# Second network: seven block products instead of eight in the up projection, weight sums resident, w_out streamed

**Profile.** One profiled execution on the slowest core, in us unless ns is written; L12 is line 12 of the kernel. 1 busy time (PEld: TensorE's weight loads), 2 busy tenths in 40 slices (PEclk: granted clock), 3 DMA queues, 4 the chain that ended last, 5 costly groups with the idle time before them and its releaser, 6 DMA issues.

```text
span 1502.1 us, 24960 instructions
## 1 busy us (share of the span) xinstructions
PE 1483.3 (99%) x8553; PEld 1244.9 (83%) x8554; DVE 563.6 (38%) x1308; ACT 433.7 (29%) x805; POOL 120.6 (8%) x134
## 2 busy tenths in 40 slices
PE   8999998999999999999999999999999999999999
PEld 7999987888888888887888888888888888888887
DVE  6657765522225222224432232322223232232322
ACT  4445552311113211113432232222223222232222
POOL 3333321100000000000000000000000000000000
PEclk9999999999999999999999999999999999999999
DMA  9899837511111111113301010100101010010000
GB/s 201 208 220 221 179 92 250 182 44 47 42 42 42 42 42 42 45 68 99 112 8 50 1 56 0 56 0 0 56 0 56 0 52 4 0 56 0 28 0 28
DMA packets 151289, 100.33 MB, mean 67 GB/s; under 512 B 117084, under 2 KB 125440, under 8 KB 151232
## 3 DMA queue, kind: packets, MB, share of 16 engines
q1 hardware_dynamic: 142416, 71.77, 18.2%
q0 software_dynamic: 7952, 27.68, 5.1%
q10 hardware_dynamic: 864, 0.14, 0.1%
HBM read 68.71 MB, written 30.85 MB: 66 GB/s over the span
## 4 chain that ended last, share of the span: by engine, by line
PE 98%; DMA 1%; DVE 0%; ACT 0%; issue 0%; SPq 0%; POOL 0%; POOLq 0%; DVEq 0%; ACTq 0%
PE bank L1080 90%; PE bank L1262 2%; PE bank L1233 1%; PE bank L1098 1%; PE bank L1106 1%; PE bank L1130 1%; PE bank L1311 1%; PE bank L1089 0%; DMA y_in<-y_rows 0%; DMA y_rows<-y_sb,meta 0%; DMA x_sorted<-x_row,place_i 0%; DMA x_in<-x_sorted 0%; DVE xt_l L889 0%; DVE scores_sb L843 0%; ACT L557 0%
## 5 line engine op out<-in xcount | busy, mean ns | idle before, releaser
L1080 PE MATMUL bank<-x2t_h,w2nd 128*128 128x512 f32 x1152 | 378.0, 390 | 1.2 <-DVE x2t_l L1041 1.2
L1080 PE MATMUL bank<-w2nd,sq_h 128*128 128x512 f32 x1152 | 357.0, 391 | 0.0
L1048 DVE TENSOR_TENSOR sq<-relu 128x512 f32<-128x512 f32 x144 | 99.7, 692 | 520.2 <-ACT relu L695 520.1
L1080 PEld LDWEIGHTS bank<-x2t_h,w2nd 128*128 128x128 f32 x1152 | 216.9, 188 | 46.6 <-issue 1.4
L1080 PEld LDWEIGHTS bank<-w2nd,sq_h 128*128 128x128 f32 x1152 | 214.5, 188 | 45.8 <-issue 2.5
L695 ACT ACTIVATE relu<-bank 128x512 f32<-128x512 f32 x144 | 86.2, 599 | 552.7 <-PE bank L1080 552.7
L1080 PE MATMUL bank<-x2t_l,w2nd 128*128 128x512 f32 x576 | 224.6, 390 | 0.0
L1080 PE MATMUL bank<-w2nd,sq_l 128*128 128x512 f32 x576 | 224.3, 389 | 0.0
L1080 PEld LDWEIGHTS bank<-x2t_l,w2nd 128*128 128x128 f32 x576 | 108.5, 188 | 22.6
L1080 PEld LDWEIGHTS bank<-w2nd,sq_l 128*128 128x128 f32 x576 | 108.1, 188 | 22.7
L1080 PE MATMUL bank<-w_h,xt_h 128*128 128x512 f32 x296 | 120.2, 406 | 2.1 <-DVE xt_l L889 2.1
(11 more groups left out here) (156 smaller groups left out, 1614.6 us busy)
## 6 DMA issues: line engine op xcount, KB each, us to landing
x_in<-x_sorted SPq DMA_DIRECT2D x37, 260.0 KB, 2.6
y_in<-y_rows SPq DMA_DIRECT2D x36, 256.0 KB, 3.4
out<-out_sb SPq DMA_DIRECT2D x36, 256.0 KB, 2.1
qkv<-in_k SPq DMA_DIRECT2D x32, 256.0 KB, 3.6
qkv<-in_q SPq DMA_DIRECT2D x32, 256.0 KB, 4.6
qkv<-in_v SPq DMA_DIRECT2D x32, 256.0 KB, 4.9
w_raw<-in_moe_w POOLq DMA_DIRECT2D x4, 2048.0 KB, 11.2
w_raw<-in_moe_w SPq DMA_DIRECT2D x16, 256.0 KB, 4.5
```

Source lines behind the costliest of these rows:

```text
L1048: dve.tensor_tensor(sq[:, c % 2, :], relu2[:, c % 2, :], relu2[:, c % 2, :], ALU.mult).then_inc(sq_ready, 1)
L1080: return nc.tensor.matmul(*args, skip_group_check=True, **kw)
```

**Timings so far.**

| | before |
|---|---|
| median of 3 runs | 1503.77 us (1503.29 to 1506.88) |
| profiled execution, its own time | 1503.64 us |
| its span in the trace | 1502.1 us |
| granted TensorE clock, mean | 0.995 |
| TensorE busy | 1483.3 us (99%) |
| weight loads, in parallel with it | 1244.9 us (83%) |
| DVE busy | 563.6 us (38%) |
| ACT busy | 433.7 us (29%) |
| first up matmul of group 1 | 788.09 us |
| chain that ended last | 98% TensorE |

**Computes.**

```python
def reference(**kwargs):
    ...
    attn_out = _attn_ref(**attn_kwargs)          # 8 x 8 heads, 576 positions, 64 each, decayed scores, no softmax
    B, H, S, D = attn_out.shape
    x = np.ascontiguousarray(attn_out.transpose(0, 2, 1, 3)).reshape(B * S, H * D)     # 4608 x 512
    x = _moe_ref(x=x, **moe_kwargs)              # 8 experts, one for each token, 512 -> 1024 -> 512
    return _moe2_ref(x=x, **moe2_kwargs)

def _moe2_ref(x, w_in, w_out):                   # w_in 512 x 2048, w_out 2048 x 512
    h = np.maximum(x @ w_in, 0.0)
    return (h * h @ w_out).astype(np.float32)
```

**Modification.** Let a pair of chunks be hidden columns c and c + 1024 (128 each). The 512 inputs are cut into two halves, the 512 tokens of a group too, so that the up projection of a pair is a product of 2 x 2 blocks: w_in gives A11, A12, A21, A22 and the tokens give B11 to B22. Instead of eight block products of 256 x 128 x 256 there are seven, by the Winograd form of Strassen's identity:

- weight sums S1 = A21 + A22, S2 = S1 - A11, S3 = A11 - A21, S4 = A12 - S2, token sums T1 = B12 - B11, T2 = B22 - T1, T3 = B22 - B12, T4 = T2 - B21
- the products A11 B11, S2 T2, S3 T3, S1 T1, A12 B21, -A22 T4 and S4 B22, each of six matmuls with 256 columns (two input blocks, three split products)
- four results, of which one (C11) comes out of PSUM and three are completed on DVE from sums U2, U3

DVE computes the weight sums (three pairs during the expert network, five in group 0) and the token sums of each group, then ACT and DVE split all seven of each. That takes 112 KB a partition for w_in, so w_out no longer stays: its 16 chunks are loaded and split again in every group, two at a time. A group then has 336 matmuls of 256 columns in the up projection and, as before, 192 of 512 in the down projection. On TensorE the first five products of a pair stand ahead of the first down block of the pair before, the last two between its two down blocks. The output rows leave through two buffers instead of four, and the loops over groups are unrolled. Some buffers of the expert network move, and its first four tiles are unrolled. Removed lines are not shown here; they are functions of the kernel above.

```diff
--- before.py
+++ after.py
...
+        w_up = at("w_up", 0, [P, FPAIRS, 2, 7, KH, P], F32R)
+        xs = at("xs", 112, [P, 2, 7, KH, HALF], F32R)
+        t_raw = at("t_raw", 140, [P, KH, 4, HALF])
+        u_sb = at("u_sb", 148, [P, 2, HALF])
+        sq = at("sq", 150, [P, 4, HALF])
+        sq_h = at("sq_h", 154, [P, 2, 4, HALF], F32R)
+        sq_l = at("sq_l", 162, [P, 2, 4, HALF], F32R)
+        wout_raw = at("wout_raw", 170, [P, 2, DIM])
...
+            for g in range(GROUPS):
+                for i in range(KF2):
+                    load_wout(KF2 * g + i)
+                    if i == 1 and g == 0:
+                        load_late(EARLY)
+                        load_late(EARLY + 1)
+                    if i == 1 and g > 0:
+                        store_out(g - 1)
+                    if g == 0 and i in (6, 8, 10):
+                        load_late(EARLY + i // 2 - 1)
...
+            def w_high(c):
+                stage, mixed, arrived, value = stage_of(c)
+                act.wait_ge(arrived, value)
+                act.activation(w_up[:, c, 0, W_A11:W_A12 + 1].rearrange("p i k f -> p (i k) f"), stage[:, 0], ACT.Copy)\
+                   .then_inc(w_up_h, 1)
+                act.activation(w_up[:, c, 0, W_N22], stage[:, 1, KH:KD], ACT.Copy, scale=-1.0).then_inc(w_up_h, 1)
+                act.wait_ge(w_mixed, 4 * (c + 1))
+                act.activation(w_up[:, c, 0, W_S1:W_S4 + 1], mixed[:], ACT.Copy).then_inc(w_up_h, 1)
...
+            def xs_high(g, m, part):
+                if part == 0:
+                    act.wait_ge(t_step, 4 * (KH * g + m + 1))
+                    if g > 0:
+                        act.wait_ge(y_full, FPAIRS * g)
+                x1, x2 = (XT_NEXT if g else XT_FIRST)[m]
+                if part == 0:
+                    ins = act.activation(xs[:, 0, X_B11, m, :], x1[:, 0:HALF], ACT.Copy)
+                elif part == 1:
+                    ins = act.activation(xs[:, 0, X_T1:X_T4 + 1, m, :], t_raw[:, m], ACT.Copy)
+                else:
+                    ins = act.activation(xs[:, 0, X_B21:X_B22 + 1, m, :], x2[:].rearrange("p (a i) -> p a i", a=2), ACT.Copy)
+                ins.then_inc(xs_h_ready, 1)
+            def first_squares(q):
+                act.wait_ge(x_full, q + 1)
+                if q > 0:
+                    act.wait_ge(sq_l_ready, 2 * q)
+                act.activation(sq[:, C11, :], PXY[q % 2][0][:, 0:HALF], ACT.Relu).then_inc(relu_step, 1)
+                act.wait_ge(c22_ready, q + 1)
+                act.activation(sq[:, C22, :], sq[:, C22, :], ACT.Relu).then_inc(relu_step, 1)
+                act.wait_ge(relu_step, 2 * q + 2)
+                act.activation(sq[:, C11:C22 + 1, :], sq[:, C11:C22 + 1, :], ACT.Square).then_inc(sq_ready, 1)
+                squares_high(q, 0)
+            def squares_high(q, i):
+                act.wait_ge(sq_ready, 2 * q + i + 1)
+                if q >= 2 and i == 0:
+                    act.wait_ge(down_done, 2 * (q - 1))
+                act.activation(sq_h[:, q % 2, 2 * i:2 * i + 2, :], sq[:, 2 * i:2 * i + 2, :], ACT.Copy).then_inc(sq_h_ready, 1)
...
+            def w_mix(c):
...
+                s1, s2, s3, s4 = (mixed[:, i] for i in range(4))
+                dve.tensor_tensor(s1, a21, a22, ALU.add).then_inc(w_mixed, 1)
+                dve.tensor_tensor(s3, a11, a21, ALU.subtract).then_inc(w_mixed, 1)
+                dve.wait_ge(w_mixed, 4 * c + 1)
+                dve.tensor_tensor(s2, s1, a11, ALU.subtract).then_inc(w_mixed, 1)
+                dve.wait_ge(w_mixed, 4 * c + 3)
+                dve.tensor_tensor(s4, a12, s2, ALU.subtract).then_inc(w_mixed, 1)
+            def w_low(c):
...
+                dve.wait_ge(w_up_h, 3 * c + 2)
+                dve.tensor_tensor(w_up[:, c, 1, W_A11:W_A12 + 1].rearrange("p i k f -> p (i k) f"), stage[:, 0],
+                                  w_up[:, c, 0, W_A11:W_A12 + 1].rearrange("p i k f -> p (i k) f"), ALU.subtract)\
+                   .then_inc(w_up_l, 1)
+                dve.scalar_tensor_tensor(out=w_up[:, c, 1, W_N22], in0=stage[:, 1, KH:KD], scalar=-1.0,
+                                         in1=w_up[:, c, 0, W_N22], op0=ALU.mult, op1=ALU.subtract).then_inc(w_up_l, 1)
+                dve.wait_ge(w_up_h, 3 * c + 3)
+                dve.wait_ge(w_mixed, 4 * c + 4)
+                dve.tensor_tensor(w_up[:, c, 1, W_S1:W_S4 + 1], mixed[:], w_up[:, c, 0, W_S1:W_S4 + 1], ALU.subtract)\
+                   .then_inc(w_up_l, 1)
...
+            def wout_low(s):
+                dve.wait_ge(wout_h_ready, s + 1)
+                dve.tensor_tensor(wout_l[:, s % 2, :], wout_raw[:, s % 2, :], wout_h[:, s % 2, :], ALU.subtract)\
+                   .then_inc(wout_l_ready, 1)
+            def x_mix(g, m):
+                x1, x2 = (XT_NEXT if g else XT_FIRST)[m]
+                b11, b12, b21, b22 = x1[:, 0:HALF], x1[:, HALF:GROUP], x2[:, 0:HALF], x2[:, HALF:GROUP]
+                t1, t2, t3, t4 = (t_raw[:, m, i] for i in range(4))
+                s0 = 4 * (KH * g + m)
+                dve.wait_ge(x2_transposed, KH * g + m + 1)
+                if g > 0:
+                    dve.wait_ge(xs_l_ready, xs_count(g - 1, m, 1))
+                dve.tensor_copy(t3, b12).then_inc(t_step, 1)
+                dve.wait_ge(t_step, s0 + 1)
+                dve.tensor_tensor(t1, t3, b11, ALU.subtract).then_inc(t_step, 1)
+                dve.wait_ge(t_step, s0 + 2)
+                dve.tensor_tensor(t2, b22, t1, ALU.subtract)
+                dve.tensor_tensor(t3, b22, t3, ALU.subtract).then_inc(t_step, 1)
+                dve.wait_ge(t_step, s0 + 3)
+                dve.tensor_tensor(t4, t2, b21, ALU.subtract).then_inc(t_step, 1)
+            def xs_low(g, m, part):
+                x1, x2 = (XT_NEXT if g else XT_FIRST)[m]
+                dve.wait_ge(xs_h_ready, xs_count(g, m, part))
+                if part == 0:
+                    ins = dve.tensor_tensor(xs[:, 1, X_B11, m, :], x1[:, 0:HALF], xs[:, 0, X_B11, m, :], ALU.subtract)
+                elif part == 1:
+                    ins = dve.tensor_tensor(xs[:, 1, X_T1:X_T4 + 1, m, :], t_raw[:, m], xs[:, 0, X_T1:X_T4 + 1, m, :],
+                                            ALU.subtract)
+                else:
+                    ins = dve.tensor_tensor(xs[:, 1, X_B21:X_B22 + 1, m, :], x2[:].rearrange("p (a i) -> p a i", a=2),
+                                            xs[:, 0, X_B21:X_B22 + 1, m, :], ALU.subtract)
+                ins.then_inc(xs_l_ready, 1)
+            def first_sums(q):
+                px, py = PXY[q % 2]
+                u2, u3 = u_sb[:, 0], u_sb[:, 1]
+                dve.wait_ge(x_first, q + 1)
+                dve.tensor_copy(u3, px[:, 0:HALF]).then_inc(u3_ready, 1)
+                dve.wait_ge(u3_ready, 2 * q + 1)
+                dve.tensor_tensor(u2, u3, px[:, HALF:GROUP], ALU.add).then_inc(u2_ready, 1)
+                dve.wait_ge(u2_ready, q + 1)
+                dve.wait_ge(y_first, q + 1)
+                dve.tensor_tensor(u3, u2, py[:, 0:HALF], ALU.add).then_inc(u3_ready, 1)
+                dve.wait_ge(u3_ready, 2 * q + 2)
+                if q > 0:
+                    dve.wait_ge(sq_h_ready, 2 * q)
+                dve.tensor_tensor(sq[:, C22, :], u3, py[:, HALF:GROUP], ALU.add).then_inc(c22_ready, 1)
+            def squares_low(q, i):
+                dve.wait_ge(sq_h_ready, 2 * q + i + 1)
+                dve.tensor_tensor(sq_l[:, q % 2, 2 * i:2 * i + 2, :], sq[:, 2 * i:2 * i + 2, :],
+                                  sq_h[:, q % 2, 2 * i:2 * i + 2, :], ALU.subtract).then_inc(sq_l_ready, 1)
+            def last_squares(q):
+                py = PXY[q % 2][1]
+                dve.wait_ge(y_full, q + 1)
+                dve.tensor_tensor(sq[:, C21:C12 + 1, :], u_sb[:, 0:1].broadcast_to([P, 2, HALF]),
+                                  py[:].rearrange("p (a i) -> p a i", a=2), ALU.add).then_inc(c_mixed, 1)
+                dve.wait_ge(c_mixed, q + 1)
+                dve.scalar_tensor_tensor(out=sq[:, C21:C12 + 1, :], in0=sq[:, C21:C12 + 1, :], scalar=0.0,
+                                         in1=sq[:, C21:C12 + 1, :], op0=ALU.max, op1=ALU.mult).then_inc(sq_ready, 1)
...
+            for m in range(KH):
+                x_mix(0, m)
+            for m, part in xs_order(0):
+                xs_low(0, m, part)
+            wout_low(0)
+            for g in range(GROUPS):
+                q = FPAIRS * g
+                first_sums(q)
+                squares_low(q, 0)
+                last_squares(q)
+                squares_low(q, 1)
+                for p in range(FPAIRS - 2):
+                    wout_low(2 * (q + p) + 1)
+                    first_sums(q + p + 1)
+                    squares_low(q + p + 1, 0)
+                    if g == 0 and p + 2 >= EARLY:
+                        w_mix(p + 2)
+                    wout_low(2 * (q + p) + 2)
+                    last_squares(q + p + 1)
+                    squares_low(q + p + 1, 1)
+                    if g == 0 and p + 2 >= EARLY:
```

(185 more changed lines are left out.)

228 lines of the change are left out of this document (93 added, 135 removed).

**Effect.** Change in run time: +5.4%.

The changed kernel takes 1584.92 us (median of 4 runs, 1580.22 to 1587.42) against 1503.53 us: 1.0535 times as long, 95% interval 1.052 to 1.0551, or 81 us more. The profiled execution took 1586.1 us, with a span of 1584.5 us.

The account below looks back on a forecast made before the run. The prediction took TensorE to bound the second network. From 1503.8 us it took 49 for cheaper matmuls and added 36 for waits (8 start, 8 group 0, 20 group ends): 1491 us, range 1466 to 1522.

Parts of the forecast that it names:

- TensorE bounds the second network, 227 ns for a 512-column matmul: Second network before the change: TensorE busy for all of 100 us at full clock, 227 ns for each 512-column matmul.
- A 256-column matmul costs 0.1134 us, half of a 512-column one: Up projection: 336 matmuls at 0.1134 us replace 192 at 0.2267 us in each of nine groups, -49 us.
- the strongest way to the other side: Up matmuls: 14 ns is a fixed cost, so 256 columns take 0.121 us; gives back 23 us, for 1514 us.
- Weight loads of 0.19 to 0.20 us overlap: Up matmuls: weight loads listed with 192 ns overlap, as narrow matmuls start 0.11 us apart with a load each.
- A steady pair loses nothing to the sums on DVE: Pair of chunks: combining takes DVE 6 us of 10.2, two products cover the wait before the fifth: no loss.
- The start loses 8 us: Start of the second network: ten mixing steps and the splits of seven blocks precede the first products, 8 us lost.
- Group 0 loses 8 us on its weights: Group 0: DVE also mixes and splits weights, 4 us more per pair for five pairs, 8 us lost.
- Eight group ends lose 20 us on the token mixing: Group ends: second half of token mixing outlasts the 8 us of down products hiding it, 2.5 us each, 20 in all.
- The clock: Second network: TensorE was read as running at full clock, and the sum held no term for a lower clock.

Follow-up runs that it names:

- the three edits together: Changed kernel with a group's last output copy moved later, group 0's late weights neither mixed nor split, and w_out not streamed: 1509.85 us, ratio 1.0038.

**Why the prediction was wrong.**

**The cause of the outcome.** The seven products did save TensorE time: a pair of chunks takes 10.52 us instead of 48 matmuls of 512 columns at 0.2267 us = 10.88 us, 0.36 us less, or 26 us in 72 pairs. But about 107 us were lost elsewhere, which makes the 81 us. The loss is TensorE standing for results of DVE and ACT, and running at half clock behind the long stands: pieces of mixing, splitting and copying of 0.42 to 1.22 us, which by their sum fit beside TensorE's work, stand in one queue ahead of the sum that TensorE needs next. With the mixing and splitting of the weights of pairs 3 to 7 and the w_out stream left out, one output copy moved and the first sums of one pair moved, TensorE's own work unchanged, the kernel took 1496.0 us against 1503.9 us for the kernel before; so 89 us of the 1584.9 hung on that work and its order in the queues (the loads that went with it included).

**Where the 107 us lie** (times of groups against those of before less the saved 0.36 us per pair): 5 us before group 0, 36 us in group 0, 60 us in groups 1 to 7, 6 us in group 8. Summed over the starts of the second network's matmuls, spacings that exceed the usual one by over 0.3 us hold about 70 us (TensorE stands), and those that exceed it by less hold about 36 us, 32 us more than the 4 us of the kernel before (mostly the lower clock behind a stand); with the 5 us ahead of group 0 that is the 107 us.

Step by step:

- **TensorE bounds the second network, 227 ns for a 512-column matmul: right** for the kernel before (TensorE busy for all of 100 us).
- **A 256-column matmul costs 0.1134 us, half of a 512-column one: wrong size.** It costs 0.120 us. I had inferred proportion from a 128-column matmul at 0.11 us, but that one is a transpose or half of a plain f32 product (144 such products in the program leave 288 records), not an fp32r product as in the change: 128 columns take 0.11 us there, and 256 of fp32r take 0.12. It was no evidence for the price of columns. Cutting the up matmuls of the kernel before in two made it 24 us slower, 14 ns for each matmul that came in with its weight load; how much of that is the load's, no run tells. The saving was 26 us and not 49. I had named this as the strongest way to the other side, with 1514 us, which is still 71 us below the measured time. The Trainium skill ("TensorE: Matmul & The Clock Gate", section "Back-to-back issue gap") says that in a stream of load and matmul pairs the spacing is set by both operations, and gives about 131 ns for 512 columns. The first fits the trace, in which each of these matmuls has its load and 256 columns take 120 ns, more than half of 227; the second does not, and the measured 227 ns stands.
- **Weight loads of 0.19 to 0.20 us overlap: right.** 201 ns of load at a spacing of 120 ns delayed nothing that a run shows: in the kernel that took 1496.0 us the loads were busy for 90% of a stretch in which TensorE was busy for 99.5%, at full clock.
- **A steady pair loses nothing to the sums on DVE: right.** It takes 10.52 us, DVE busy for 5.8 us of it (four sums of 0.42, six pieces of 0.69 us).
- **The start loses 8 us: too small, about 13 us.** Group 0 begins 5.3 us late, and waits again for its token parts (1.31 us) and its first sums (2.29 us). At the start of its second pair's last two products it is 9 us behind what its matmuls cost in a full stream, 5 us of it at the lower clock (60 products in 10.10 us instead of 7.4); the kernel before lost 1.6 us in its own group 0.
- **Group 0 loses 8 us on its weights: wrong, 27 us.** I had charged 1.6 us for each of five pairs, with no reason given: my own 6 + 4 us of DVE in a pair of 10.2 us leave no loss at all. The split is a chain through both engines in a fixed order (mix, then ACT's high part behind the squares, then DVE's low part behind theirs), and the next pair waits for its end: 3.04 us in each of four pairs, 1.4 to 1.6 us more at the lower clock each, and at the end the token load that is ordered behind the last split (5.72 us). Without that work the kernel took 1558.4 us instead of 1584.9.
- **Eight group ends lose 20 us on the token mixing: wrong in place and size.** The first product of a group started without a gap; the mixing wasn't what TensorE waited for directly. It waited 3.04 us for U2, the sum ahead of a pair's fifth product, because DVE's queue held two output copies with a store between them, and up to 2.5 us for the same sum in the second pair, where no down block hides the squares, and 0.59 us in the last pair, where the first half of the token mixing stands ahead of the sum. With the lower clock that is together 8.5 us per group for groups 1 to 7. I had not followed the queue past the mixing, and had not asked what one output buffer per engine does. Moving the one copy took the first stall to 0.20 us, and gained only 17 us, because the second took over part of it.
- **The clock: a term put at nothing.** The stretch that I had read showed 1.00. The changed kernel's mean is 0.972 against 0.995. After a gap of 3 us, 30 matmuls took 5.32 us instead of 3.76. In the kernel that took 1496.0 us a stretch of 100 us in the second network was back at 1.00. The same page of the Trainium skill (section "What's actually happening") describes a gate that halves the array's clock from 2.4 to 1.2 GHz by how busy the array has been; the trace agrees, with the granted clock at a mean of 0.74 in the 5 us that hold the end of a 3.04 us stand.

So the steps that failed are the price of a 256-column matmul (23 us too little) and the cost of waiting for DVE and ACT, clock included (36 us put, about 107 us measured). The direction was lost by the second: with the right price alone the sum still gave 1514 us, and the 71 us that were missing from the waits bring it to 1585.

What stays open: how much of the 14 ns is the weight load's; how the 38 us of the w_out stream divide between DVE's splits, ACT's and the loads, and how the full kernel, with all its work, would do with the queues in a better order.

**What to carry to other kernels.**

An identity that trades TensorE work for work on other engines has to be costed as a schedule, at its seams: in the steady state DVE had over 40% to spare and nothing was lost, while the seam between two groups cost 8.5 us. Busy time that fits says nothing about when a value is ready. Follow the queue of the helping engine, instruction by instruction, from the start of a stage to the first value that TensorE needs, with every wait in it (a single output buffer is a wait for a store). Take the price of a smaller matmul from the same type of matmul at two sizes, and add to each gap what the matmuls behind it lose to the lower clock: here half as much again as the gap itself.

**What was not expected of the hardware.**

- fp32r matmuls with a weight load each are 227 ns apart at 512 columns and 120 ns at 256 (the latter in the changed kernel and in the kernel before with its up matmuls cut in two): (227 - 120)/256 = 0.418 ns for a column, which is 2.4 GHz, and 13 ns fixed.
- At the lower clock nothing fixed is left to see: from 719.38 to 721.94 us in group 0 of the changed kernel six spacings of 512-column matmuls took 2.56 us, 0.427 us each, which is 512 columns at 1.2 GHz.
- Stands of 2.5 to 3 us on TensorE were followed by matmuls at the lower clock (30 in 5.32 us and in 5.15 us instead of 3.76 us, 6 in 1.31 us instead of 0.98 us). Behind the stand of 0.20 us that was left with the copy moved, 42 matmuls took 5.41 us, close to their usual spacing (5.20 us). Stands of 1.44 us, one in each group with the three edits together, left the granted clock at 1.00 in the 300 us that were read; behind a stand of 1.96 us in the changed kernel (ended at 1123.5 us) it was at the lower level from 1124.8 us on. No run varies the length of a stand alone.
